# The key image of an attention kernel, loaded by two DMA queues in turn

## What was changed

The parts with even numbers stay on the sync engine's queue; those with odd numbers are issued by ScalarE at the head of its program. `w_sr` goes behind part 4 (with the sync queue's own third part ahead of it). The sync engine then waits until part 9, the tenth, has landed before it issues the first q and the weights. No arithmetic changes.

```diff
+        def image_cols(m):
+            j, g, count = parts[m]
+            return slice(g * POOL * C, (g + count) * POOL * C)
+
+        def image_part(m):
+            j = parts[m][0]
+            return kv_sb[:, j * KVW:(j + 1) * KVW][:, image_cols(m)]
+
...
             for m, (j, g, count) in enumerate(parts):
-                part = slice(g * POOL * C, (g + count) * POOL * C)
-                sp.dma_start(kv_sb[:, j * KVW:(j + 1) * KVW][:, part], kv_rows[j, :, part]).then_inc(kv_in[m], 16)
-                if m == 3:
+                if m % 2 == 0:
+                    sp.dma_start(image_part(m), kv_rows[j, :, image_cols(m)]).then_inc(kv_in[m], 16)
+                if m == 4:
                     sp.dma_start(w_sr_sb[:], w_sr).then_inc(wsr_in, 16)
+            sp.wait_ge(kv_in[PARTS - 4], 16)
             load_first_q(0)
             sp.dma_start(w_raw[:, IN1:IN1 + F], w_in1).then_inc(w_in[0], 16)
             load_first_q(1)
...
+            for m, (j, g, count) in enumerate(parts):
+                if m % 2:
+                    nc.scalar.dma_start(image_part(m), kv_rows[j, :, image_cols(m)]).then_inc(kv_in[m], 16)
             for j in range(KVROWS):
                 keys = slice(j * KJ, (j + 1) * KJ)
                 act.wait_ge(cols_used, j + 1)
```

## The computation

```python
kv_pool = kv.reshape(B, H // r, r, W // r, r, C).mean(axis=(2, 4))   # r = 4
k = v = kv_pool.reshape(B, -1, C) @ w_sr
s = scale * (q @ k.transpose(0, 2, 1))
a = np.exp(s - s.max(-1, keepdims=True))
a /= a.sum(-1, keepdims=True) + 1e-09
x = (a @ v).reshape(B * S, D)
h = x @ w_in;   y = (h * np.clip(h + 3.0, 0.0, 6.0) / 6.0) @ w_out
h2 = y @ w_in2; g = np.where(h2 >= 1, h2, np.where(h2 <= -1, 0.0, (h2 + 1) ** 2 / 4))
out = g @ w_out2
```

## Baseline

| | before |
|---|---|
| median of 3 runs | 1295.06 us (1293.85 to 1295.59) |
| profiled execution | 1293.82 us |
| its span | 1292.1 us |
| TensorE (PE) busy | 1278.7 us, 99% |
| VectorE (DVE) busy | 1217.3 us, 94% |
| ScalarE (ACT) busy | 1140.5 us, 88% |
| GpSimd (POOL) busy | 415.8 us, 32% |
| DMA kv_sb<-in_kv on the chain that ended last | 1% |

### One profiled run, no edit

One profiled execution on the slowest core, in us unless ns is written; L12 is line 12 of the kernel. 1 busy time (PEld: TensorE's weight loads), 2 busy tenths in 40 slices (PEclk: granted clock), 3 DMA queues, 4 the chain that ended last, 5 costly groups with the idle time before them and its releaser, 6 DMA issues.

```text
span 1292.1 us, 18038 instructions
## 1 busy us (share of the span) xinstructions
PE 1278.7 (99%) x5893; PEld 1062.7 (82%) x5893; DVE 1217.3 (94%) x1173; ACT 1140.5 (88%) x1315; POOL 415.8 (32%) x193
## 2 busy tenths in 40 slices
PE   8999999999999999999999999999999999999998
PEld 7788888888888888888888888888888888888886
DVE  6799999999999999999999999999999999999898
ACT  3787998989989989899899898998998989988997
POOL 1534504315235143151351432513505325132000
PEclk9999999999999999999999999999999999999999
DMA  9111130220320302203213022031130220210001
GB/s 339 22 17 37 21 66 23 43 58 9 65 50 15 65 18 47 57 8 65 48 17 65 15 50 57 8 65 44 21 65 12 53 57 1 58 40 18 9 9 17
DMA packets 117733, 56.67 MB, mean 44 GB/s; under 512 B 102848, under 2 KB 104000, under 8 KB 117440
## 3 DMA queue, kind: packets, MB, share of 16 engines
q1 hardware_dynamic: 116640, 56.07, 18.7%
q10 hardware_dynamic: 1056, 0.13, 0.1%
HBM read 16.84 MB, written 6.29 MB: 18 GB/s over the span
## 4 chain that ended last, share of the span: by engine, by line
PE 93%; DVE 5%; ACT 1%; DMA 1%; issue 0%; SPq 0%; ACTq 0%
PE ps L910 38%; PE ps L942 38%; PE ps L791 7%; PE ps L804 7%; DVE gate L674 2%; DVE g_lo L680 2%; PE ps L845 1%; DMA kv_sb<-in_kv 1%; DVE negmax L582 1%; DVE gate L669 0%; PE ps L853 0%; PE ps L861 0%; PE ps L833 0%; ACT probs L435 0%; DVE pt_lo L642 0%
## 5 line engine op out<-in xcount | busy, mean ns | idle before, releaser
L680 DVE TENSOR_TENSOR g_lo<-gate,g_hi 128x1024 fp32r<-128x1024 f32 x384 | 543.6, 1416 | 1.2 <-ACT g_hi L498 1.2
L674 DVE SCALAR_TENSOR_TENSOR gate<-gate,ps 128x1024 f32<-128x1024 f32 x384 | 464.9, 1211 | 10.2 <-ACT gate L492 9.3
L498 ACT ACTIVATE g_hi<-gate 128x1024 fp32r<-128x1024 f32 x384 | 402.8, 1049 | 3.1 <-DVE gate L674 3.0
L366 POOL TENSOR_TENSOR pt_lo<-pt,pt_hi 128x1024 fp32r<-128x1024 f32 x63 | 151.8, 2409 | 606.3 <-ACT pt_hi L440 606.3
L942 PE MATMUL ps<-g_hi,w_hi 128*128 128x512 f32 x768 | 299.1, 389 | 0.1
L942 PE MATMUL ps<-g_hi,w_lo 128*128 128x512 f32 x768 | 298.8, 389 | 0.0
L942 PE MATMUL ps<-g_lo,w_hi 128*128 128x512 f32 x768 | 295.9, 389 | 1.3 <-DVE g_lo L680 1.3
L361 POOL TENSOR_TENSOR probs<-probs,rinv 128x768 f32<-128x768 f32 x91 | 216.5, 2388 | 109.1 <-DVE rinv L591 109.1
L484 ACT ACTIVATE gate<-ps 128x1024 f32<-128x1024 f32 x192 | 197.1, 1027 | 54.5 <-PE ps L910 54.4
L482 ACT ACTIVATE gate<-ps 128x1024 f32<-128x1024 f32 x192 | 196.2, 1022 | 47.8 <-PE ps L910 45.6
L492 ACT ACTIVATE gate<-gate 128x1024 f32<-128x1024 f32 x187 | 198.5, 1062 | 6.0
(11 more groups left out here) (76 smaller groups left out, 1406.4 us busy)
## 6 DMA issues: line engine op xcount, KB each, us to landing
pt<-turned_p SPq DMA_DIRECT2D x336, 96.0 KB, 2.2
out<-out_sb SPq DMA_DIRECT2D x94, 64.0 KB, 1.8
kv_sb<-in_kv SPq DMA_DIRECT2D x11, 512.0 KB, 8.1
q_in<-in_q SPq DMA_DIRECT2D x88, 64.0 KB, 2.2
w_raw<-in_moe_w_in SPq DMA_DIRECT2D x2, 1024.0 KB, 15.2
kv_sb<-in_kv SPq DMA_DIRECT2D x2, 256.0 KB, 12.2
out_sb<-in_q SPq DMA_DIRECT2D x1, 256.0 KB, 12.7
q_in<-in_q SPq DMA_DIRECT2D x1, 256.0 KB, 12.7
```

What stands on the lines that cost most here:

```text
L366: nc.gpsimd.tensor_tensor(piece(pt_lo, g), piece(pt, g), piece(pt_hi, g).bitcast(F32), ALU.subtract).then_inc(pt_lo_done, 1)
L498: nc.scalar.activation(g_hi[:, n % RING, :], gate[:, n % RING, :], ACT.Copy).then_inc(g_hi_done, 1)
L674: nc.vector.scalar_tensor_tensor(out=gate[:, n % RING, :], in0=gate[:, n % RING, :], scalar=6.0 if mlp == 1 else 1.0, in1=hidden, op0=ALU. ...
L680: nc.vector.tensor_tensor(g_lo[:, n % RING, :], gate[:, n % RING, :], g_hi[:, n % RING, :].bitcast(F32), ALU.subtract).then_inc(g_lo_done, 1)
```

## Timing with the edit

The kernel needs nearly the same time, 0.19% more.

| | before | after |
|---|---|---|
| median, 18 runs each | 1294.66 us (1293.74 to 1295.70) | 1297.30 us (1295.51 to 1299.01) |
| profiled execution | 1293.82 us | 1297.42 us |
| its span | 1292.1 us | 1295.7 us |
| PE busy | 1278.7 us | 1279.2 us |
| DVE busy | 1217.3 us | 1216.8 us |

The ratio after to before is 1.0019, with a 95% interval of 1.0013 to 1.0026: the change makes the kernel slower. Busy times hardly moved; the first scores start 3.57 us later, and the two profiled executions differ by 3.60 us. Between these two executions, then, all of the loss is made before 27.4 us. The medians differ by less, 2.64 us, because the profiled execution of the kernel before is one of its quickest, and 8 of its 18 runs took more than 1295.0 us.

The account below looks back on a forecast made before the run. It took the start to be bound by the key image's arrival, then TensorE: 0.8 to 1.4 us won, 0.7 given back, less 0.2 for w_sr, net gain 0.3 to 0.9 us; predicted 1294.4 us, range 1292.8 to 1296.0.

Parts of the forecast that it names:

- a gain of 0.3 to 0.9 us at the start: Net gain claimed at 11.96 us, where TensorE takes the fourth sum of columns, passed through the serial rest to the end.
- The small w_sr transfer no longer stands ahead of the fifth part, minus 0.2 us: In the image's transfers: 65 KB no longer ahead of the fifth part, taking 0.2 us off what is given back.
- From 11.96 us everything behind is serial on TensorE, so what counts is the fifth part: TensorE packed, 5.97 of 6.00 us from 12 to 18 us; only the fifth part's move forward was to count.
- Some 0.8 to 1.4 us of DMA time is won on the ramp: At the copy's start: two queues filling the engines at 377 GB/s remove part of the slow ramp, 0.8 to 1.4 us.
- wait for half of the sixth part: Parts in pairs share bandwidth, so the fifth lands after half of the sixth's 524 KB at 384 GB/s, 0.7 us given back.
- The weights land at 22.5 to 24 us and the slack covers it: First weights, issued about 16.5 us, land near today's 24.44; ScalarE's 0.72 us wait before the first exponential should cover it.
- The rival of the prediction: Late issue leaves a transfer gap, weights land 3 us late, all wait for first softmax: 1297.5 us; slower by over 0.2%: 0.05.

Follow-up runs that it names:

- the control run: The kernel before with more throwaway transposes (30 instead of 24 at the start; 8, 6 and 9 behind parts 0, 1 and 2): 1294.90 us against 1293.95.

## Looking back

### Why the prediction was wrong

It forecast 1294.4 us, at most 1296.0, from a gain of 0.3 to 0.9 us at the start. Measured were 1297.30 against 1294.66 us, slower by 0.13 to 0.26%. The ratio of 1.0019 lies just inside the 0.2% to which the prediction gave most of its chances, but it went the other way and the time lies above the range. The main cause is that the small `w_sr` transfer held back one of the two queues while the parts are used strictly in turn, so that TensorE ran dry; its clock then fell to half. In the profiled executions the first scores start at 27.39 instead of 23.82 us: 2.08 us because part 6 (the seventh) came late, 1.49 us in the stretch at half clock.

**"The small w_sr transfer no longer stands ahead of the fifth part, minus 0.2 us": the step that failed.** It priced the transfer by its bytes and gave it no price for the parts behind it. It now stood ahead of part 6, in a queue that takes turns with the other packet for packet: from 10 to 11 us ScalarE's queue moved 99 packets with 0.34 MB, the sync engine's 95 packets with 0.06 MB. Between parts 4 and 6 lie 2.63 us when w_sr is halved over both queues, 4.30 us as in the change and 5.27 us when it is sent twice: 1.67 us for whole instead of halved, 0.97 for the second, where its bytes are 0.16 us. With w_sr in a third queue they are 2.57 us, as with one queue before. With this corrected alone, by halving w_sr, VectorE went on with part 6 at 13.84 instead of 15.53 us, and the kernel took 1296.05 us against 1294.26 for the kernel before on the same chip; what was left there is the clock, for in the three of ten runs in which it stayed up the time was 1294.09 to 1294.69 us.

**"From 11.96 us everything behind is serial on TensorE, so what counts is the fifth part": wrong once the order breaks.** TensorE was full (5.97 of 6.00 us) because the parts came evenly and in order. After the change VectorE waited 2.34 us for part 6, until 15.53 us, while part 7 had landed at 13.3 us. TensorE was busy for 4.47 of 6.00 us, and part 6 was pooled 2.08 us late. A stretch without idle time in the trace before was taken for a limit; it was also a condition.

**The clock was left out of the sum.** From 18.8 to 22.2 us the granted clock was 0.50 (1.2 GHz), behind gaps of 1.05 and 0.45 us and others, and the lateness grew from 2.08 to 3.57 us by part 8. With more throwaway transposes (`keep_warm`) in the gaps of the changed kernel, and part 6 as long waited for, the clock stayed at 1.00 and the kernel took 1295.59 us (1294.03 before on the same chip). Two of the changed kernel's own 18 runs kept their clock, and they took 1295.5 us. In the other direction, the kernel before without the transposes between the parts of the first two rows took 1301.08 us against 1293.95, its clock at 0.50 from 10.9 to 31.4 us. The gaps make the fall likely and not certain: with two queues and no wait for the tenth part, one execution had TensorE busy for 4.60 of 6.00 us from 12 to 18 us and kept its clock at 1.00. The Trainium skill, "TensorE: Matmul & The Clock Gate", section "HAM oscillation — how this bites in real kernels", describes waits for DMA that let the clock fall again and again. The trace agrees in kind only: here the clock fell once before the first scores, and no gap between TensorE's first work and that fall was longer than 1.39 us, shorter than the waits described there.

**"Some 0.8 to 1.4 us of DMA time is won on the ramp": at the low end, and worth nothing.** By 10 us the two queues had moved 3.03 MB (0.99 up to 5 us and 2.04 after), one queue 2.71 MB (0.87 and 1.84): 0.32 MB, 0.8 us at 410 GB/s. A third of that is not the ramp but a dip of the single queue, to 311 GB/s from 9 to 10 us. The fifth part (part 4) was taken up at 11.23 us, 0.35 us later than before. The sum had it wait for half of the sixth part beside it; the sixth landed about 0.3 us behind it, so nearly all of it had been moved first. With 0.8 us won and 0.35 us lost, 1.15 us were given back where the sum had 0.5. The forecast for TensorE at 11.96 us was a gain of 0.3 to 0.9 us; measured was 12.31 us, a loss of 0.35.

**"The weights land at 22.5 to 24 us and the slack covers it": right in its effect.** They landed at 24.3 us, a little behind that, and nothing waited for them. With two queues and no wait for the tenth part the kernel took 1297.19 us, no better than the change. With one queue and the wait it took 1294.86 us against 1294.03, an interval that includes no difference, and its first scores started at 24.00 us. The rival of the prediction, weights 3 us late and 1297.5 us, came near the measured time by luck: that way was not taken.

**Both causes together account for the loss.** With w_sr halved and transposes added the kernel took 1294.67 us against 1293.95; with w_sr in a third queue and the transposes, 1294.61 us. The kernel before with added transposes took 1294.90 us, so the last half microsecond or so is not shown to be a cost of the second queue. The median of no version was below that of the kernel before. Not settled: why part 10 is taken up 0.7 to 0.9 us later (19.3 to 19.5 us instead of 18.57) in the three kernels with 30 transposes at the start.

### What to carry to other kernels

Before splitting a stream over two queues, count packets as well as bytes: a transfer of 128 short rows held up its queue here for about as many turns as one of 128 long rows, 1.67 us where its bytes are 0.16 us. Give it a queue with nothing behind it or share it evenly. Where an engine takes pieces strictly in turn, the latest piece counts and not the sum of what has landed, and a gap in TensorE's work near the start can have a second price in its clock, in the profiled execution 1.5 us on top of 2 us of late parts. Whether the clock falls differs between executions, so read the granted clock beside each time before two times are compared.

### What the runs showed of the hardware beside this

- The times of one and the same kernel fall in groups some 1.3 us apart. In the executions of changed kernels that were profiled in the upper group, the granted clock falls for a few microseconds at 54 to 62 us, or a little later, behind a stretch in which TensorE is busy for 2.4 to 3.1 of 4 us; the same stretch left the clock at 1.00 in others. For the kernel before, with groups at 1294.0 and 1295.3 us, the upper group has a mean granted clock of 0.997 to 0.999 (all runs on the chip of the control run from 1295.0 us up). Where in the kernel its clock falls is only argued: its profiled execution is of the lower group.
- The clock fell behind single gaps of no more than 1.02 us when the throwaway transposes were left out (TensorE busy for 1.86 of 4.50 us from 7.5 to 12 us). It then stayed at 0.50 for some 20 us, from 10.9 to 31.4 us, although TensorE was busy all the time from 20 to 30 us.
- A stretch at half clock that overlaps a wait can cost nothing: with w_sr sent twice the clock was at 0.50 from about 11 to 17 us, and the first scores still started 10.37 us after part 6, as at full clock.
- Two queues with transfers of 64 partitions each ran at about 300 GB/s together, whole transfers of 128 partitions at 411 to 414, although the engines were as busy.
- From 9 to 10 us the five kernels with the whole image in one queue drop to 304 to 332 GB/s, with w_sr in that queue or not, and so does the kernel with two queues and w_sr at the head (311); the other kernels with whole parts in two queues move 403 to 427 there.
